# Slot columns of 122 rows in the grouped expert products, and one gather moved forward

**Profile.** One profiled execution on the slowest core, in us unless ns is written; L12 is line 12 of the kernel. 1 busy time (PEld: TensorE's weight loads), 2 busy tenths in 40 slices (PEclk: granted clock), 3 DMA queues, 4 the chain that ended last, 5 costly groups with the idle time before them and its releaser, 6 DMA issues. The chain is left out here.

```text
span 1053.7 us, 17691 instructions
## 1 busy us (share of the span) xinstructions
PE 1013.4 (96%) x6171; PEld 900.9 (85%) x6171; DVE 582.8 (55%) x1190; ACT 447.7 (42%) x1092; POOL 350.3 (33%) x327
## 2 busy tenths in 40 slices
PE   6988899999999999999999989999999999999995
PEld 5777789888989989899887769999998989899994
DVE  4776856677576576676775644434244444444221
ACT  5877744454454534534546323333132323333110
POOL 2765656222222222222232445142331514141321
PEclk9998999999999999999999989999999999999998
DMA  8978822000000000005006334433342625333220
GB/s 178 203 183 177 254 61 60 32 2 1 30 1 14 15 1 30 1 0 190 2 11 223 113 117 130 146 100 134 134 162 103 192 106 174 118 107 106 76 69 27
DMA packets 100806, 99.62 MB, mean 95 GB/s; under 512 B 72770, under 2 KB 73250, under 8 KB 100736
## 3 DMA queue, kind: packets, MB, share of 16 engines
q1 hardware_dynamic: 89120, 67.16, 21.7%
q0 software_dynamic: 10000, 31.15, 9.5%
q10 hardware_dynamic: 1616, 0.39, 0.2%
HBM read 80.61 MB, written 20.07 MB: 96 GB/s over the span
## 5 line engine op out<-in xcount | busy, mean ns | idle before, releaser
L1662 POOL TENSOR_TENSOR g_lo<-gate,g_hi 128x384 fp32r<-128x384 f32 x95 | 97.7, 1028 | 298.9 <-ACT g_hi L973 298.8
L1032 ACT ACTIVATE uh_hi<-ps 128x320 fp32r<-128x320 f32 x112 | 48.9, 437 | 285.1 <-PE ps L153 282.5
L151 PE MATMUL ps<-ux_hi,w_lo 128*128 128x320 f32 x448 | 138.6, 309 | 0.4 <-DVEq L1612 0.4
L153 PE MATMUL ps<-ux_hi,w_hi 128*128 128x320 f32 x448 | 138.4, 309 | 0.0
L152 PE MATMUL ps<-ux_lo,w_hi 128*128 128x320 f32 x448 | 138.4, 309 | 0.0
L151 PE MATMUL ps<-x_hi,w_lo 128*128 128x384 f32 x384 | 133.5, 348 | 1.3 <-DVE gate L1186 1.2
L1406 DVE SCALAR_TENSOR_TENSOR uh_lo<-ps,uh_hi 128x320 fp32r<-128x320 f32 x112 | 55.1, 492 | 143.8 <-ACT uh_hi L1032 142.5
L153 PE MATMUL ps<-x_hi,w_hi 128*128 128x384 f32 x384 | 129.3, 337 | 0.0
L152 PE MATMUL ps<-x_lo,w_hi 128*128 128x384 f32 x384 | 129.2, 336 | 0.0
L151 PE MATMUL ps<-w_hi,g_lo 128*128 128x512 f32 x288 | 114.0, 396 | 0.0
L153 PE MATMUL ps<-w_hi,g_hi 128*128 128x512 f32 x288 | 113.9, 396 | 0.0
(11 more groups left out here) (214 smaller groups left out, 2060.7 us busy)
## 6 DMA issues: line engine op xcount, KB each, us to landing
xT<-in_w SPq DMA_DIRECT2D x32, 1024.0 KB, 8.0
out<-table SPq DMA_DIRECT2D x18, 256.0 KB, 3.1
y_rows<-y_sb SPq DMA_DIRECT2D x6, 768.0 KB, 3.5
w_raw<-in_w_in SPq DMA_DIRECT2D x8, 512.0 KB, 5.4
y_sb<-in_w_out SPq DMA_DIRECT2D x16, 256.0 KB, 2.6
q_raw<-in_q SPq DMA_DIRECT2D x40, 96.0 KB, 3.5
v_raw<-in_v SPq DMA_DIRECT2D x28, 128.0 KB, 3.1
k_raw<-in_k SPq DMA_DIRECT2D x37, 96.0 KB, 3.3
```

The costliest lines, as they stand in the source:

```text
L151: nc.tensor.matmul(psum, s_lo, m_hi, start=start, stop=False)
L153: return nc.tensor.matmul(psum, s_hi, m_hi, start=False, stop=stop)
L1032: nc.scalar.activation(u_h[0][:, f, piece_at[piece]], psH[:, f % 2, 0:UH], ACT.Relu).then_inc(u_hhi, 1)
L1662: nc.gpsimd.tensor_tensor(g2[1][:, f % 2, :], gate[:, f % 2, :], g2[0][:, f % 2, :], ALU.subtract).then_inc(glo_done, 1)
```

**Timings so far.**

- time, median of 3 runs: 1053.31 us (1052.72 to 1053.68)
- time of the profiled execution: 1055.48 us
- span of the profiled execution, first to last instruction: 1053.7 us
- mean granted clock of TensorE: 0.989 of full
- PE busy: 1013.4 us, 96% of the span
- units: 7, each 58.3 us apart

**Computes.**

```python
logits = x @ w_gate
noise_scale = np.log1p(np.exp(x @ w_noise))
noisy_logits = logits + noise_scale * noise
top2 = np.argpartition(-noisy_logits, 2, axis=1)[:, :2]
...                                   # top2_w: softmax over the two
for e in range(E):                    # E = 8, x: 2304 x 512, w1[e]: 512 x 1024, w2[e]: 1024 x 512
    for k in range(2):
        mask = top2[:, k] == e
        h = np.maximum(x[mask] @ w1[e], 0.0)
        out[mask] += top2_w[mask, k, None] * (h @ w2[e])
```

**Modification.** The rows of a slot column become 122 (R) of the 128 partitions. A unit is 610 rows, in pieces of 306 and 304 columns: of the third slot column, the rows from MID = 60 on belong to piece 0 and the first 60 to piece 1. The planner's divisions go by 122 and 610 in place of 128 and 640; SLOTC stays at 20 and UNITS_MAX at 14. The last partitions of a gather have no row of the expert: their index is 0, and their scatter index lies out of bounds.

`u_row` moves into the third quarter of `raw`, and `u_x` into and behind the fourth. DVE's `part(QUANTA + 2)` goes ahead of `finish(2)`. POOL issues `unit_x(0, 0)` right behind `gather_x(5)`, ahead of `scatter(2)`, with the fixed column SLOTC, after waiting for `w_lo` of 7. PE reads the bounds of the first expert's units ahead of its wait for `x_lo`.

```diff
 EARLY = 4
+R, MID = 122, 60
 UB, UB_A = 5, 3
-UH = UB * P // 2
-SLOTC = -(-NB // UB) * UB
+PIECE = (3 * R - MID, 2 * R + MID)
+SLOTC = -(-N // (R * UB)) * UB
-UNITS_MAX = E - 1 + 2 * N // (UB * P)
+UNITS_MAX = E - 1 + 2 * N // (UB * R)
...
-        UA = UB_A * P
+        UA = UB_A * R
-        u_x = [at(raw_at + 4 * (2 * QW + n * DC * UA), f"ux_{m}", [P, DC, UA], F32R) for n, m in enumerate(("hi", "lo"))]
-        u_row = at(raw_at + 4 * (2 * QW + 2 * DC * UA), "u_row", [P, UB_A, ROW])
+        u_row = at(raw_at + 4 * 2 * QW, "u_row", [P, UB_A, ROW])
+        u_x = [at(raw_at + 4 * (3 * QW + n * DC * UA), f"ux_{m}", [P, DC, UA], F32R) for n, m in enumerate(("hi", "lo"))]
...
-        block_at = [UA - UH, UA - UH + P, UA - P, 0, P]
+        block_at = [UA - PIECE[0], UA - PIECE[0] + R, UA - R, 0, R]
...
-            whole, half = gathered(piece), (P // 2, P) if piece == 0 else (0, P // 2)
+            whole, half = gathered(piece), (MID, R) if piece == 0 else (0, MID)
...
-                        x = nc.tensor.transpose(psX[j % UB_A][:, d, :], u_row[:, j % UB_A, d * P:(d + 1) * P], ident[:])
+                        x = nc.tensor.transpose(psX[j % UB_A][:, d, 0:R], u_row[0:R, j % UB_A, d * P:(d + 1) * P], ident[0:R, 0:R])
...
-                        x = split_product(nc, psH[:, f % 2, 0:UH], [w[:, d, f * P:(f + 1) * P] for w in unit_weights(e)[0]],
+                        x = split_product(nc, psH[:, f % 2, 0:PIECE[piece]], [w[:, d, f * P:(f + 1) * P] for w in unit_weights(e)[0]],
...
-                        x = split_product(nc, psO2[j % UB_A], [h[:, f, block_at[j]:block_at[j] + P] for h in u_h],
+                        x = split_product(nc, psO2[j % UB_A][0:R], [h[:, f, block_at[j]:block_at[j] + R] for h in u_h],
...
+            bounds = units_of(pe, 1)
             pe.wait_ge(x_lo, last + 2)
             unit_x(0, 0)
             second_product(last)
             for e in range(1, E):
-                first_u, end_u = units_of(pe, e)
+                first_u, end_u = bounds if e == 1 else units_of(pe, e)
...
-                nc.vector.tensor_scalar(skip, ps_count[:, 0:1], -1.0, float(EARLY * P),
+                nc.vector.tensor_scalar(skip, ps_count[:, 0:1], -1.0, float(EARLY * R),
...
             low_x(4)
+            part(QUANTA + 2)
             finish(2)
             low_h(3)
-            part(QUANTA + 2)
             part(QUANTA + 3)
...
                 pool.wait_ge(x_read, g + 2)
                 gather_x(g + 2)
+                if g + 2 > EARLY:
+                    pool.wait_ge(w_lo, 2 * QUANTA - 1)
+                    unit_x(0, 0, SLOTC, 1)
                 if g + 2 != EARLY:
                     scatter(g - 1)
                 gather_acc(g)
             last = last_tile(pool)
-            pool.wait_ge(w_lo, 2 * QUANTA)
-            unit_x(0, 0, unit_col(pool, 0), 1)
             with pool.Fori(EARLY, last + 1) as g:
```

More of the change, by code:

```diff
@@ L199, in program @@
         res = at(gate_at, "res", [P, DM])
-        UA = UB_A * P
+        UA = UB_A * R
         u_h = [at(x2_at, "uh_hi", [P, FC2, UA], F32R), at(g2_at, "uh_lo", [P, FC2, UA], F32R)]
         assert 4 * FC2 * UA <= g2_at - x2_at and g2_at + 4 * FC2 * UA <= y_at + 4 * DM
-        u_x = [at(raw_at + 4 * (2 * QW + n * DC * UA), f"ux_{m}", [P, DC, UA], F32R) for n, m in enumerate(("hi", "lo"))]
-        u_row = at(raw_at + 4 * (2 * QW + 2 * DC * UA), "u_row", [P, UB_A, ROW])
-        assert 2 * QW + 2 * DC * UA + UB_A * ROW <= DC * N
+        u_row = at(raw_at + 4 * 2 * QW, "u_row", [P, UB_A, ROW])
+        u_x = [at(raw_at + 4 * (3 * QW + n * DC * UA), f"ux_{m}", [P, DC, UA], F32R) for n, m in enumerate(("hi", "lo"))]
+        assert UB_A * ROW <= QW and 3 * QW + 2 * DC * UA <= DC * N
         u_acc = [y_sb[:, 1, :], y_sb[:, 2, :], x_row[:, 0:DM]]
@@ L411, in summed @@
             return range(UB_A - 1) if piece == 0 else range(UB_A - 1, UB)
-        piece_at = (slice(UA - UH, UA), slice(0, UH))
-        block_at = [UA - UH, UA - UH + P, UA - P, 0, P]
+        piece_at = (slice(UA - PIECE[0], UA), slice(0, PIECE[1]))
+        block_at = [UA - PIECE[0], UA - PIECE[0] + R, UA - R, 0, R]
         def inputs(piece):
-            whole, half = gathered(piece), (P // 2, P) if piece == 0 else (0, P // 2)
-            parts = [(j, 0, P) for j in whole if j != UB_A - 1] + [(UB_A - 1, *half)]
+            whole, half = gathered(piece), (MID, R) if piece == 0 else (0, MID)
+            parts = [(j, 0, R) for j in whole if j != UB_A - 1] + [(UB_A - 1, *half)]
             return [(j, slice(a, b), slice(block_at[j] + a, block_at[j] + b)) for j, a, b in parts]
@@ L1031, in unit_h @@
                     act.wait_ge(u_l1, 2 * FC2 * u + FC2 * piece + f + 1)
-                    nc.scalar.activation(u_h[0][:, f, piece_at[piece]], psH[:, f % 2, 0:UH], ACT.Relu
+                    nc.scalar.activation(u_h[0][:, f, piece_at[piece]], psH[:, f % 2, 0:PIECE[piece]], ACT.Relu
                                          ).then_inc(u_hhi, 1)
@@ L1255, in route @@
                     link(nc.vector.reduce_sum(place[:], scratch[:], AX_X))
-                    link(nc.vector.tensor_scalar(block_of[:], place[:], 1.0 / P, 0.5 / P - 0.5, ALU.mult, ALU.add))
+                    link(nc.vector.tensor_scalar(block_of[:], place[:], 1.0 / R, 0.5 / R - 0.5, ALU.mult, ALU.add))
                     link(nc.vector.tensor_scalar(block_of[:], block_of[:], ROUND, -ROUND, ALU.add, ALU.add))
-                    link(nc.vector.scalar_tensor_tensor(out=low[:], in0=block_of[:], scalar=-float(P),
+                    link(nc.vector.scalar_tensor_tensor(out=low[:], in0=block_of[:], scalar=-float(R),
                                                         in1=place[:], op0=ALU.mult, op1=ALU.add))
@@ L1405, in unit_low_h @@
                     dve.wait_ge(u_hhi, 2 * FC2 * u + FC2 * piece + f + 1)
-                    nc.vector.scalar_tensor_tensor(out=u_h[1][:, f, piece_at[piece]], in0=psH[:, f % 2, 0:UH], scalar=0.0,
+                    nc.vector.scalar_tensor_tensor(out=u_h[1][:, f, piece_at[piece]], in0=psH[:, f % 2, 0:PIECE[piece]], scalar=0.0,
                                                    in1=u_h[0][:, f, piece_at[piece]], op0=ALU.max, op1=ALU.subtract
@@ L1428, in unit_finish @@
                 dve.wait_ge(u_sum[b], 16 * buffer_uses(u, j))
-                nc.vector.scalar_tensor_tensor(out=u_acc[b], in0=psO2[b], scalar=u_w[:, bass.ds(UB * u + j, 1)],
-                                               in1=u_acc[b], op0=ALU.mult, op1=ALU.add).then_inc(u_done, 1)
+                nc.vector.scalar_tensor_tensor(out=u_acc[b][0:R], in0=psO2[b][0:R], scalar=u_w[0:R, bass.ds(UB * u + j, 1)],
+                                               in1=u_acc[b][0:R], op0=ALU.mult, op1=ALU.add).then_inc(u_done, 1)
             def unit_parts(u, e, first_u, ks):
@@ L1467, in make_plan @@
                 link(nc.vector.tensor_copy(rows, ps_count[0:1, :]))
-                link(nc.vector.tensor_scalar(units, rows, 1.0 / (UB * P), 0.5 - 0.5 / (UB * P), ALU.mult, ALU.add))
+                link(nc.vector.tensor_scalar(units, rows, 1.0 / (UB * R), 0.5 - 0.5 / (UB * R), ALU.mult, ALU.add))
                 link(nc.vector.tensor_scalar(units, units, ROUND, -ROUND, ALU.add, ALU.add))
```

4 lines of the change are left out of this document (2 added, 2 removed).

**Outcome.** Change in run time: -0.78%.

The changed kernel takes 1045.63 us (median of 5 runs, 1044.27 to 1047.99), the kernel before on the same chip 1053.68 us (1052.72 to 1056.14): a ratio of 0.9922, 95% interval 0.9902 to 0.9942, so 8.05 us less. The forecast was 1044.1 us, range 1040.8 to 1047.0. The profiled execution took 1044.93 us, its span 1043.2 us. Lines of code stand one or two further down than before: `split_product` is at L152 to L154, the unit's transposes at L742.

The account below looks back on a forecast made before the run. The prediction took PE, busy for 96% of the span, to bound the kernel. Columns 8.4, gathers -0.4 and seam 1.2 sum to 9.2 us, from the median 1053.31 to 1044.1 us, range 1040.8 to 1047.0.

Parts of the forecast that it names:

- Number of units: Units stay seven, since the largest expert has 600 rows, under 610.
- Columns: Units' first products on PE: 20,160 fewer columns at 0.416 ns each, 8.4 us gained; bounds nothing and 9.2.
- What I had put at nothing: The units' transposes and `unit_second` on PE: no gain expected from either.
- The upper bound for the transposes: Units' transposes on PE: at most 140 x 6 x 0.458 ns = 0.4 us gained; nothing expected.
- Gathers: POOL's gathers inside units, wanted sooner by PE: a wait of 0.4 us charged in all; bounds 0 and 2.4.
- Seam: From expert 0's last transposes to the first unit: new order gains 1.2 us; bounds -2.4 and 3.9.
- the two chains of the forecast: At the seam, PE through `second_product(4)` and POOL through `gather_acc(4)`: both start the unit at 630.6, 1.5 us sooner.
- Rival (3): Gathers late in all six units and seam wholly in the low clock: 3.6 us gained, 1049.7 us; chance 0.08.
- DVE's splits: In the units, DVE's idle per block falls from 1.27 to 1.20 us; PE never waits for it, so hidden.
- PE's read of the bounds: At the seam, the earlier read gives nothing: the unit started 0.09 us behind DVE's `finish(4)`.
- the held `gather_x(5)`: At the seam, POOL's gather held to 605.7 lands at 609.5; PE wants it at 610.50, so hidden by 1.0 us.
- Rival (2): At the seam, POOL is not held at `gather_x(5)`: 3.9 us gained there, 1041.4 us in all; chance 0.13.

Follow-up runs that it names:

- c_after: The changed kernel again, unaltered, timed on another chip: 1043.62 us, ratio 0.9907 to the kernel before.
- e1_columns: The changed kernel's columns of 122 alone, with the seam's order of POOL, DVE and PE as in the kernel before: 1044.65 us, ratio 0.9894 to that kernel.
- e5_again: Second run of the changed kernel with `scatter(2)` put ahead of the unit's third gather, timed on another chip: 1039.19 us, ratio 0.9875 to the kernel before.
- e6_filler: The changed kernel with 16 unused matmuls of 512 columns on PE in its wait ahead of `second_product(4)`: 1044.2 us (one run).
- e2_again: The changed kernel's seam order with slot columns of 128 rows, timed again on another chip: 1051.92 us, ratio 0.998 to the kernel before.
- e2_seam: The changed kernel's seam order alone, with slot columns of 128 rows and pieces of 320: 1051.71 us, ratio 0.9961 to the kernel before.

**Why the prediction was right, and where it was off.**

**Number of units.** Seven, as forecast: the page groups the matmuls of the two widths as three lines of x448, which is 7 x 192.

**Columns: 8.4 us forecast.** The pitches were forecast at 140.8 and 140.0 ns and measured at 141.7 and 140.6, which makes 14.08 - 13.60 + 14.08 - 13.50 = 1.06 us a unit, 7.4 us in seven. The term was mis-sized by 1.0 us: the straight line between 320 and 384 columns does not hold the small steps that the run of widths showed around 300 columns. What I had put at nothing made up for it. From unit to unit the step is 58.33 - 57.10 = 1.23 us, 8.6 in seven; the other 0.17 a unit are the five blocks' transposes (0.08 to 0.09: 1.17 us in place of 1.22, and 0.76 in place of 0.79) and `unit_second`, 0.05 for each of its two pieces. The upper bound for the transposes was 0.4 us, and they gave 0.6. What in them or in `unit_second` got shorter was not tried; only the distances show it. From the first product of unit one to the last unit's transposes the change brought 8.0 us (399.27 for 407.27), and 8.4 in its second trace (398.83), where no gather is waited for.

**Gathers: 0.4 us lost, forecast and seen in the trace after.** In unit four the transposes take 816.04 - 814.84 = 1.20 us in place of 0.76, with the wait for `idx_ub`'s rows in them: 0.4. No other unit waits for them there. The 0.4 is not steady: the same wait is 0 in c_after, 0.2 in e1_columns, 0.4 in e5_again, and in e6_filler it is 0.1 in units three and four and 0.35 in unit five. So the term is right in kind, and its hit partly luck.

**Seam: 1.2 us forecast.** The replay was made on the clock of the profile before; the profile after runs 1.93 us ahead of it (transposes of `x_row` at 608.57 against 610.50). With that taken off:

| step | forecast | measured |
|---|---|---|
| `scatter(2)` | 611.92 | 611.87 |
| `gather_acc(3)` | 615.62 | 615.84 |
| sums of tile 3 | 618.97 | 619.32 |
| `second_product(4)` | 620.97 | 621.32 |
| first unit | 628.67 | 629.55 |

Each is within 0.35 us up to `second_product(4)`; the last step was 0.5 us short, for the clock came back only near 626, 4.6 us behind the start of the product. Of the two chains of the forecast PE's alone set the start: `gather_acc(4)` was issued at 624.49 and not at 625.27 (627.2 on the forecast's clock), and `finish(4)` waited for PE. So this pair of executions shows 0.68 us, not the 1.5 of the replay. Over all traces the forecast is good: with the old order (two traces) a is 7.8 us, with the new one and nothing else moved (five) 6.6, a steady 1.2, while b has nearly the same mean in both, 8.0 and 8.2, and scatters between 7.5 and 8.9 with the clock. How long the product runs at 0.50 makes the scatter, and not how long PE stood before it: at waits of 4.15 and 4.34 us (e2_again, e2_seam; one line of each below) the clock came back 2.9 and 6.0 us behind the start of the product (a mean of 0.75 is half of that microsecond at 0.50), and b is 7.46 and 8.87. Less half of the slow time, it is 6.0 and 5.9.

```profile
621.00:622.00 1.00, 1.00 (x5) 0.82 (x4) 0.00 (x0) 0.00 (x0) 0.28 (x1) 0.75 0.00 0
627.00:628.00 1.00, 1.00 (x6) 0.82 (x5) 0.00 (x0) 0.00 (x0) 0.00 (x0) 0.91 0.10 37
```

Together a and b are 15.8 and 14.8, a gain of 1.0. Rival (3)'s wholly low clock did not come. The seam's edits (DVE's part, POOL's order, PE's bounds) were not taken apart, so the 1.0 is of all three together.

**Sum.** By the traces the units bring 8.0 to 8.4 us and the seam 1.0, so 9.0 to 9.4 us; forecast were 9.2, and the two timings of the changed kernel gave 8.05 and 9.3. The interval of the ratio in the first, 6.1 to 10.3 us, has them all. That the sum came so near is in part luck: the columns were 1.0 us too high, and transposes and `unit_second`, which the forecast had put at nothing, made it up. The 1.5 us by which the result missed 1044.1 is below what the front of the program varies by.

**Hidden, as forecast:** DVE's splits but for unit four, where the one wait for `uh_lo` makes the first product 0.26 us longer than in the other units (0.16 before, which the forecast's "never" had missed), PE's read of the bounds (the unit starts 0.09 us behind `finish(4)`, as before, 629.55 against 629.46), and the held `gather_x(5)`, for PE's transposes at 608.57 show no wait.

**Rival (2)** fell by the step that spoke against it: `gather_x(5)` was held to the end of the part. The Trainium skill, "SBUF — State Buffer", section "Who interferes with whom", infers that descriptor generation is not blocked by such an instruction; in this case `scatter(2)` begun inside a part took 2.15 us for 1.03, and `gather_x(5)` 2.33, so here the indirect DMA is blocked. Whether it is held at its descriptors or at reading its indices, no run tells.

**What I left out.** The forecast took the order on POOL as given and priced it well, but did not ask who waits for what in it. The three gathers that went ahead of `scatter(2)` are wanted at 615.48 by a PE that then waits 4.42 us for the chain behind `scatter(2)`. With one of them behind it, the change is worth 13.7 us (1052.9 to 1039.19), and not 9.3 (to 1043.62).

**What to carry to other kernels.**

When a step is moved ahead on a queue, ask for every instruction that it overtakes how long the chain behind that one is: here `scatter(2)` had the sums, `finish(3)`, `low_h(4)` and PE's matmuls behind it, the third gather had none, and swapping the two won 4 us. A wait of PE that is long enough to bring the clock down costs twice, once as the wait and once in the matmuls behind it (0.9 to 1.4 us here), so shortening such a wait far enough can win more than the wait itself: 1.34 us left the clock at 1.00, 3.66 us and more did not, and nothing between was tried. A release that stands behind an unrelated wait in program order (`finish(4)` here, 1.0 us of the seam) is found by asking what the releasing engine was doing in the moment before.

**What the runs showed of the hardware.**

- A POOL instruction that begins while DVE runs a subtraction of 128x2048 with both inputs in SBUF is held to its end: the copy of 0.19 us took 1.70, indirect DMAs of 1.0 us took 1.98 to 2.34, and those ended 0.9 us behind the part. With the part moved away, the copy took 0.20 and the gather 1.02. Beside DVE's `h_lo`, which has one input in PSUM, the gather at 606.98 took its 1.00 us.
- PE's granted clock went to 0.50, the 1.2 GHz level, in the wait of 4.42 us and came back 4.6 us after work began, in other traces with waits of 3.66 to 4.45 us after 2.9 to 6.0 us; with a wait of 1.34 us or with filler in the wait it stayed at 1.00.
- The pitch of matmuls in their moving columns is 0.435 ns a column from 240 to 320, with small steps: 137.6 ns for 300 and 140.5 for 302.
- `gather_acc(3)` took 3.3 to 3.6 us from issue to use with the new order in most kernels, and 4.1 and 4.2 in two of them. No run tells why.
- The first 550 us, which no edit of these touches, differ by up to 6 us between executions, and by 2.1, 2.4 and 0.3 us between two executions of one kernel (the order with `scatter(2)` ahead, the seam alone, the changed kernel); so a half of a change that is worth 1 us needs its trace, for its time alone said 3.9 on one chip and 1.8 on another.
